# Rank-32 mixing done pair by pair with four stacked copies, and the first dense tile rounded inside the attention steps

## The chip, the core and the metric

The kernel runs on one core of a Trainium2 chip. The metric is the device time of one execution in microseconds (us). Five engines of the core work side by side, each through its own list of instructions, and meet only at semaphores that the program sets and waits for: TensorE (PE; its weight loads are listed as PEld), VectorE (DVE), ScalarE (ACT), GpSimd (POOL) and SyncE (SP), which here only issues DMAs.

## The reference

Three stages follow one another. The first is attention over 4 batches and 8 heads of 576 tokens and 64 features, in two forms that are added: a pooled one (groups of 4 tokens averaged) and a local one (tokens less than 4 apart). The second mixes tokens through a rank-32 product and adds a hidden layer of 2048. The third is a gated layer of 1024 with a convolution over three tokens.

```python
out = repeat(sm_attn(q_d, k_d, v_d), 4) + local_attn(q, k, v)     # q_d, k_d, v_d: means over 4 tokens
x = out.transpose(0, 2, 1, 3).reshape(4, 576, 512)
h = x.transpose(0, 2, 1) @ U @ V                # U: 576 x 32, V: 32 x 576: the mixing
u = x + h.transpose(0, 2, 1)
x = u + maximum(u @ w_ch1, 0) @ w_ch2           # 512 -> 2048 -> 512
h = maximum(x @ w_in, 0)                        # 512 -> 1024
conv = sum(conv_w[k] * shifted(h, k) for k in range(3))
y = (h * sigmoid(conv)) @ w_out                 # 1024 -> 512
```

## The kernel before

Attention goes by **pairs**: two heads make 128 features, so there are 16 pairs, four of them to a batch. The loop over n = 0 to 15 is a software pipeline written out by hand for every engine. In step n TensorE makes the local scores of pair n (`local_scores`, L445 and L451), turns the exponentials of pair n-2 (`transposes`, L481 and L471), makes the pooled scores of pair n (`pooled_scores`, L464), the outputs of pair n-2 (`output_step`: L471, L501, L511), and turns the finished pair n-3 into token rows (`tokens`, L521). DVE finds maxima and sums and adds the two outputs into `xt` (`store_pair`, L925), ACT takes exponentials and copies out of PSUM, POOL normalises and splits weights. Nothing is scheduled by a tool: the order of the calls is the order on each engine, and `wait_ge` holds an engine, with all that is queued behind it, until a semaphore has reached a count.

**The mixing** has two halves. `mix_down` (L533) multiplies the token rows `xq` by `um`, which is U; each of its five products has 128 token rows as the stationary operand's rows and 32 columns of `um` moving, and leaves the pair's features on the partitions. When the four pairs of a batch are done, `copy_zt` (DVE, L933) copies the sums twice over, `turn_z` (PE, L540) turns them, `round_z` (ACT, L766) rounds them to the fast format fp32r and `residual_z` (DVE, L937) takes the rounding error of the second copy, so that `z4` holds high parts on partitions 0 to 31 and low parts on 32 to 63. `mix_up` (L551 and L552) multiplies that by V, rounded (`vm_hi`) and its error (`vm_lo`), one product for each, and `add_mix` (DVE, L943) adds each piece of 288 tokens to `xt`. There are 32 pieces: 4 batches, 4 groups of features (c), 2 halves of the tokens (s). A batch is mixed in the steps of the next batch; the last batch is mixed after the loop.

**The dense part** goes through the tokens in five tiles of 462 or 460 columns. `round_x` (ACT, L770) and `residual_x` (DVE, L949) split a tile into high and low parts; `hidden` (PE, L435 to L437, twelve products) makes one of 16 hidden chunks, `relu` (ACT) and `residual_h` (DVE) split it, and `add_chunk` adds its product with `w_ch2`. The first five chunks of tile 0 are put between the last attention steps; `add_chunk(0, 0)` waits until all of the mixing is stored (`u_stored`).

`W_ORDER` lists the 256 KB weight slots in the order in which SP loads them and POOL splits them; `SPLIT_AT` names the steps n in which POOL splits one inside the loop. The names that the change touches most:

```python
z4 = sb("z4", [2 * RANK, 2, DM], F32R, stack=att)
um = sb("um", [128, TB, 2 * RANK], stack=att)
vm = sb("vm", [2 * RANK, SEQ], stack=att)
sd = ps[0:GH, 2:4, 0:2 * GROUPS]         # pooled scores: banks 2 and 3 of PSUM
slots = ps[:, 4:6, :]                    # turned tiles: banks 4 and 5
```

Of the kernel before, what the change touches and what calls it, by code (L numbers as in the profile page):

```python
# [42 lines left out]
DM = HEADS * HD  # L43
# [18 lines left out]
SPLIT_AT = (4, 6, 8, 10, 12, 14)  # L62
LAST_OF = {PAIRS * b + PAIRS - 1: b for b in range(BATCH)}
W_ORDER = ([("w1", m) for m in range(6)] + [("w2", 0), ("w2", 1), ("w1", 6), ("w2", 2), ("w1", 7), ("w2", 3)]
# [5 lines left out]
def build(nc, qk_t, v_win, v_grp, u_mix, v_mix, w_slots, conv_w, out):  # L70
    with ExitStack() as ctx:
# [39 lines left out]
        xq = sb("xq", [128, 2, TB, 128], stack=att)  # L111
        zt = sb("zt", [128, KC, 2, RANK], stack=att)
        um = sb("um", [128, TB, 2 * RANK], stack=att)
        vm = sb("vm", [2 * RANK, SEQ], stack=att)
        vm_hi = sb("vm_hi", [2 * RANK, SEQ], F32R, stack=att)
        vm_lo = sb("vm_lo", [2 * RANK, SEQ], F32R, stack=att)
        z4 = sb("z4", [2 * RANK, 2, DM], F32R, stack=att)
        idf = sb("idf", [128, 128], stack=att)
# [11 lines left out]
        recd = sb("recd", [GH, 2, 4], stack=att)  # L130
        att.close()
# [23 lines left out]
        vm_lo_made = sem("vm_lo_made")  # L155
# [29 lines left out]
        zt_made = sem("zt_made")  # L185
        z_ready = sem("z_ready")
# [39 lines left out]
        zt_ps = ps[:, 7, 384:384 + KC * RANK].rearrange("p (c r) -> p c r", c=KC)  # L226
# [4 lines left out]
        def z_ps(b):  # L231
            return ps[0:2 * RANK, 7 if b == BATCH - 1 else 4, :]

        def u_bank(b, c, s):

            if b < BATCH - 2 or (b == BATCH - 2 and c == 0):
                return 4
            if b == BATCH - 2:
                return {(1, 0): 6, (1, 1): 6, (2, 0): 4, (2, 1): 5, (3, 0): 6, (3, 1): 4}[c, s]
            return 4 + (2 * c + s) % 4  # L240

        def u_ps(b, c, s):
            return ps[:, u_bank(b, c, s), 0:TN]
# [32 lines left out]
        def _(sp):  # L276
# [34 lines left out]
            for n in range(RING, NP):  # L311
                load_qk(n)
                load_vg(n)
                load_vw(n)
                if n in (8, 10):
                    load_stage(n // 2)
            sp.dma_start(taps[:], conv_w).then_inc(taps_loaded, 16)
            for n in range(6, len(W_ORDER)):
                load_stage(n)
# [12 lines left out]
        def _(pool):  # L332
# [73 lines left out]
            for n in range(6, 2 * MC):  # L406
# [23 lines left out]
        def _(pe):  # L430
# [58 lines left out]
            def local_output(n):  # L489
# [5 lines left out]
                if n - 2 in LAST_OF or n - 3 in LAST_OF:  # L495
                    pe.wait_ge(zt_made, LAST_OF[n - 2 if n - 2 in LAST_OF else n - 3] + (n - 3 in LAST_OF))
# [27 lines left out]
            def mix_down(n):  # L524
                pe.wait_ge(xq_ready, n + 1)
                pe.wait_ge(pair_stored, min(n + 2, NP))
                if n == 0:
                    pe.wait_ge(um_loaded, 16)
                elif n % PAIRS == 0:
                    pe.wait_ge(zt_made, n // PAIRS)  # L530
# [6 lines left out]
            def turn_z(b):  # L537
                pe.wait_ge(zt_made, b + 1)
                for c in range(KC):
                    last = t.transpose(z_ps(b)[:, c * 128:(c + 1) * 128], zt[:, c, :, :], idf[:])  # L540
                last.then_inc(z_ready, 1)

            def mix_up(b, c, s, stored):

                pe.wait_ge(zlo_ready, b + 1)
                pe.wait_ge(vm_lo_made, 1)
                if stored:
                    pe.wait_ge(u_stored, stored)
                zc = z4[:, b % 2, c * 128:(c + 1) * 128]
                tok = slice(s * TN, (s + 1) * TN)  # L550
                t.matmul(u_ps(b, c, s), zc, vm_lo[:, tok], start=True, stop=False)  # L551
                t.matmul(u_ps(b, c, s), zc, vm_hi[:, tok], start=False, stop=True).then_inc(u_ready, 1)  # L552
# [15 lines left out]
            def add_chunk(tile, m):  # L568
# [4 lines left out]
                if m == 0:  # L573
                    if tile == 0:
                        pe.wait_ge(u_stored, 2 * KC * BATCH)
# [17 lines left out]
            def output_step(n, up=None, turn=None):  # L593

                first = 8 * up[0] + 2 * up[1] if up else 0
                if turn is not None:
                    pe.wait_ge(plt_ready, n + 1)
                    turn_z(turn)
                elif up:
                    pe.wait_ge(plt_ready, n + 1)  # L600
                    mix_up(*up, 0, first)
                second_transposes(n)
                if n >= 2:
                    mix_down(n - 2)
                local_output(n)
                if up and turn is not None:
                    pe.wait_ge(zlo_ready, turn + 1)
                    mix_up(*up, 0, first)
                elif up:
# [504 lines left out]
```

## Time and profile before

| | |
|---|---|
| three runs | 770.94, 773.4 (median), 778.93 us |
| profiled execution | 775.61 us, span 773.8 us, mean granted TensorE clock 0.978 |
| TensorE busy | 752.3 us (97% of the span) |
| VectorE, ScalarE, GpSimd busy | 308.7, 231.6, 170.0 us |
| DMA | 37.97 MB, most of it in the first 140 us |

The span runs from the first to the last instruction; the execution has 1.8 us around it. A granted clock of 1.00 in a stretch is 2.4 GHz for TensorE, and 0.50 is 1.2 GHz. A row of the timeline merges like instructions: its first number is the start of the first, its second the time from there to the end of the last, as modelled. An fp32 product is two instructions in the trace, so the five products of `mix_down` are ten.

### The profile page before, as it was taken

How to read it: one execution, taken by the hardware profiler on the slowest of the kernel's cores; microseconds unless marked ns; L12 is line 12 of the kernel's file. 1: busy time of each engine (PE TensorE's matmuls, PEld its weight loads, DVE VectorE, ACT ScalarE, POOL GpSimd, SP SyncE). 2: the span in 40 equal slices, each digit the busy share in tenths (PEclk: the TensorE clock that was granted, in tenths of full speed). 3: DMA queues.
4: the chain of work that ended last, by engine and by line, in shares of the span. 5: the costliest groups of instructions: out<-in, count | busy, mean ns of one | idle time of the engine just before them, and what ended most of it. 6: DMA issues, size and time to landing. Idle time of an engine off the chain costs nothing. (4 is left out here: it accounts for less than half of the span.)

```text
span 773.8 us, 12177 instructions
## 1 busy us (share of the span) xinstructions
PE 752.3 (97%) x4989; PEld 658.1 (85%) x4989; DVE 308.7 (40%) x547; ACT 231.6 (30%) x520; POOL 170.0 (22%) x219
## 2 busy tenths in 40 slices
PE   6999999899999999999999999999989999999998
PEld 4787877778888888888888888888878888888887
DVE  6778876441113111221122112211058392929281
ACT  3465545311111111211121112011136372727271
POOL 5567756619600000000000001433200000000000
PEclk8599999999999999999999999999999999999999
DMA  9546434204300000000000000111000101010101
GB/s 251 181 133 192 156 129 141 78 27 136 110 1 0 1 1 1 0 1 1 1 1 0 1 1 15 54 55 42 0 1 1 49 1 50 1 49 1 50 1 49
DMA packets 16166, 37.97 MB, mean 49 GB/s; under 512 B 1968, under 2 KB 4656, under 8 KB 16112
## 3 DMA queue, kind: packets, MB, share of 16 engines
q1 hardware_dynamic: 16112, 37.20, 15.2%
q8 instruction: 40, 0.66, 0.3%
q14 instruction: 14, 0.11, 0.0%
HBM read 32.47 MB, written 4.72 MB: 48 GB/s over the span
## 5 line engine op out<-in xcount | busy, mean ns | idle before, releaser
L956 DVE SCALAR_TENSOR_TENSOR h_lo<-ps,h_hi 128x462 fp32r<-128x462 f32 (+1 forms) x80 | 51.1, 639 | 320.9 <-ACT h_hi L778 320.9
L778 ACT ACTIVATE h_hi<-ps 128x462 fp32r<-128x462 f32 (+1 forms) x80 | 44.6, 557 | 351.9 <-PE ps L437 351.9
L435 PE MATMUL ps<-x_hi,wa_a 128*128 128x462 f32 (+1 forms) x320 | 120.5, 377 | 3.8 <-DVE x_lo L949 3.7
L435 PE MATMUL ps<-h_hi,wb 128*128 128x462 f32 (+1 forms) x320 | 119.9, 375 | 1.0 <-DVE xt L943 1.0
L436 PE MATMUL ps<-x_lo,wa_a 128*128 128x462 f32 (+1 forms) x320 | 120.0, 375 | 0.0
L437 PE MATMUL ps<-x_hi,wa_a 128*128 128x462 f32 (+1 forms) x320 | 119.8, 374 | 0.0
L437 PE MATMUL ps<-h_hi,wb 128*128 128x462 f32 (+1 forms) x320 | 119.7, 374 | 0.0
L436 PE MATMUL ps<-h_lo,wb 128*128 128x462 f32 (+1 forms) x320 | 119.0, 372 | 0.0
L387 POOL CAST wa_a<-stage 128x512 fp32r<-128x512 f32 x16 | 10.2, 638 | 290.9 <-PE ps L437 290.9
L435 PEld LDWEIGHTS ps<-x_hi,wa_a 128*128 128x128 f32 x320 | 60.8, 190 | 13.2 <-issue 4.1
L435 PEld LDWEIGHTS ps<-h_hi,wb 128*128 128x128 f32 x320 | 60.7, 190 | 7.8 <-issue 1.2
L436 PEld LDWEIGHTS ps<-x_lo,wa_a 128*128 128x128 f32 x320 | 60.9, 190 | 7.0
L437 PEld LDWEIGHTS ps<-h_hi,wb 128*128 128x128 f32 x320 | 60.5, 189 | 7.3
L436 PEld LDWEIGHTS ps<-h_lo,wb 128*128 128x128 f32 x320 | 60.7, 190 | 7.0
L437 PEld LDWEIGHTS ps<-x_hi,wa_a 128*128 128x128 f32 x320 | 60.6, 189 | 6.9
L435 PE MATMUL ps<-g_hi,wa_b 128*128 128x462 f32 (+1 forms) x160 | 59.7, 373 | 0.0
L437 PE MATMUL ps<-x_hi,wa_b 128*128 128x462 f32 (+1 forms) x160 | 59.5, 372 | 0.0
L436 PE MATMUL ps<-g_lo,wa_b 128*128 128x462 f32 (+1 forms) x160 | 59.5, 372 | 0.0
L435 PE MATMUL ps<-x_hi,wa_b 128*128 128x462 f32 (+1 forms) x160 | 59.5, 372 | 0.0
L436 PE MATMUL ps<-x_lo,wa_b 128*128 128x462 f32 (+1 forms) x160 | 59.5, 372 | 0.0
L437 PE MATMUL ps<-g_hi,wa_b 128*128 128x462 f32 (+1 forms) x160 | 59.4, 372 | 0.0
L425 POOL COPY hh<-hh 128x2 f32<-128x2 f32 x32 | 6.0, 187 | 141.7 <-ACT hh L830 141.7
(100 smaller groups left out, 1096.9 us busy)
## 6 DMA issues: line engine op xcount, KB each, us to landing
stage<-w_slots SPq DMA_DIRECT2D x48, 256.0 KB, 2.7
qk<-qk_t SPq DMA_DIRECT2D x16, 586.0 KB, 6.1
vw<-v_win SPq DMA_DIRECT2D x16, 320.0 KB, 3.1
vg<-v_grp SPq DMA_DIRECT2D x16, 288.0 KB
out_t<-ostage SPq DMA_DIRECT2D x12, 231.0 KB, 2.0
out_t<-ostage SPq DMA_DIRECT2D x4, 230.5 KB, 2.0
out_t<-ostage SPq DMA_DIRECT2D x4, 230.0 KB, 2.0
um<-u_mix SPq DMA_DIRECT2D x1, 160.0 KB, 13.2
```

Source lines behind the costliest of these rows:

```text
L387: g.tensor_copy(slot[:, 0, :], stage[:, n % STAGES, :]).then_inc(hi_split, 1)
L425: g.tensor_copy(hh[:, t % 2, j, 0:2], hh[:, (t - 1) % 2, j, TILES[t - 1]:TILES[t - 1] + 2]).then_inc(carry_ready, 1)
L435: t.matmul(dst, w_lo, a_hi, start=start, stop=False)
L436: t.matmul(dst, w_hi, a_lo, start=False, stop=False)
L437: return t.matmul(dst, w_hi, a_hi, start=False, stop=stop)
L778: a.activation(h_hi[:, m % 4, 0:TILES[tile]], h_ps(m, TILES[tile]), ACT.Relu).then_inc(hhi_ready, 1)
L956: v.scalar_tensor_tensor(h_lo[:, m % 4, 0:w], h_ps(m, w), 0.0, h_hi[:, m % 4, 0:w].bitcast(F32), ALU.max, ALU.subtract).then_inc(hlo_ready, 1)
```

## The change

The mixing is done for each pair as soon as its token rows are there. `um` now carries U four times and is the stationary operand of `mix_down`; the token rows move, 128 columns of them. So the sums come out already turned, four copies of 32 rows each on the 128 partitions, in columns 384 to 511 of bank 2 (bank 6 for the last two pairs). `copy_zt` and `turn_z` are gone. `round_z` and `residual_z` run once for each pair, on 128 columns. `vm4` holds V four times: rounded, error, rounded, error; with `z4` as high, high, low, low, one product of 128 rows makes a whole piece where two of 64 rows did. Since the sums share bank 2 with the pooled scores, `pooled_scores(n)` now waits for `residual_z(n-4)`, and on DVE `residual_z(n-4)` stands between `local_maxima(n)` and `pooled_maxima(n)`.

Pair n-4 is mixed in step n, so after the loop only pairs 12 to 15 are left. `round_x` and `residual_x` of tile 0 are done one group of features at a time in steps 12 to 15. Eight weight slots are split in the loop (`SPLIT_AT` had six steps), all of them `w1`, and POOL's wait for the end of the mixing moves from slot `w1` 9 to `w1` 12. `um` and `vm` are twice as large in memory and in their DMAs.

```diff
-SPLIT_AT = (4, 6, 8, 10, 12, 14)
+SPLIT_AT = (2, 4, 6, 8, 10, 12, 13, 14)
+COPIES = 4
-W_ORDER = ([("w1", m) for m in range(6)] + [("w2", 0), ("w2", 1), ("w1", 6), ("w2", 2), ("w1", 7), ("w2", 3)]
+W_ORDER = ([("w1", m) for m in range(8)] + [("w2", m) for m in range(4)]
...
+        um = sb("um", [128, TB, COPIES * RANK], stack=att)
+        vm = sb("vm", [COPIES * RANK, SEQ], stack=att)
+        vm4 = sb("vm4", [COPIES * RANK, SEQ], F32R, stack=att)
+        z4 = sb("z4", [COPIES * RANK, 2, 128], F32R, stack=att)
...
+        def z_ps(n):
+            return ps[:, 2 if n < NP - 2 else 6, 384:512]
+
+        def u_ps(n, s):
+            bank = {(NP - 2, 0): 7, (NP - 1, 0): 5, (NP - 1, 1): 7}.get((n, s), 4)
+            return ps[:, bank, 0:TN]
...
-                if W_ORDER[n] == ("w1", 9):
-                    pool.wait_ge(u_stored, 2 * KC * BATCH)
+                if W_ORDER[n] == ("w1", 12):
+                    pool.wait_ge(u_stored, 2 * NP)
...
             def pooled_scores(n):
                 pe.wait_ge(qk_pooled, n + 1)
                 if n >= 1:
                     pe.wait_ge(dexp_ready, n)
+                if n >= 4:
+                    pe.wait_ge(zlo_ready, n - 3)
...
             def mix_down(n):
                 pe.wait_ge(xq_ready, n + 1)
-                pe.wait_ge(pair_stored, min(n + 2, NP))
...
+                pe.wait_ge(dexp_ready, min(n + 4, NP))
...
-                    last = t.matmul(zt_ps[:, n % PAIRS, :], xq[0:rows, n % 2, blk, :], um[0:rows, blk, 0:RANK],
+                    last = t.matmul(z_ps(n), um[0:rows, blk, :], xq[0:rows, n % 2, blk, :],
                                     start=blk == 0, stop=blk == TB - 1, skip_group_check=True)
...
+            def mix_up(n, s):
+                pe.wait_ge(zlo_ready, n + 1)
+                pe.wait_ge(vm_made, 2)
+                t.matmul(u_ps(n, s), z4[:, n % 2, :], vm4[:, s * TN:(s + 1) * TN], start=True,
+                         stop=True).then_inc(u_ready, 1)
...
+            for n in (NP - 2, NP - 1):
+                mix_down(n - 2)
+                transposes(n)
+                output_step(n)
+                pe.wait_ge(u_stored, 2 * (n - 2) + 2)
+                tokens(n - 1)
...
+                hidden(0, n - NP + 3)
             mix_down(NP - 2)
             tokens(NP - 1)
+            hidden(0, 3)
+            mix_up(NP - 2, 0)
             mix_down(NP - 1)
+            mix_up(NP - 2, 1)
             hidden(0, 4)
+            mix_up(NP - 1, 0)
+            pe.wait_ge(u_stored, 2 * NP - 3)
+            mix_up(NP - 1, 1)
...
+                if n >= NP - KC:
+                    act.wait_ge(u_stored, 2 * KC)
+                    round_x(0, (n - NP + KC,))
...
                 if n == 1:
                     dve.wait_ge(vm_hi_made, 1)
-                    v.tensor_tensor(vm_lo[:], vm[:], vm_hi[:].bitcast(F32), ALU.subtract).then_inc(vm_lo_made, 1)
+                    for low in (slice(RANK, 2 * RANK), slice(3 * RANK, 4 * RANK)):
+                        v.tensor_tensor(vm4[low, :], vm[low, :], vm4[low, :].bitcast(F32),
+                                        ALU.subtract).then_inc(vm_made, 1)
                 if n >= 2:
                     store_pair(n - 2)
+                if n >= NP - KC:
+                    residual_x(0, 0, (n - NP + KC,))
```

On TensorE a step from the second batch on reads as follows before (step 10; `mask` and `idb` start the local scores, `plt` and `pdt` are turned exponentials, `vw` and `vd` are values):

```order
L445 MATMUL ps<-mask,idb 128x320 x2
L451 MATMUL ps<-qk 58x64 x20
L481 MATMUL ps<-idf,pl 128x122 x5
L471 MATMUL ps<-idf,pd 72x72 x4
L464 MATMUL ps<-qkd 72x144 x4
L551 MATMUL ps<-vm_lo,z 128x288
L552 MATMUL ps<-vm_hi,z 128x288
L471 MATMUL ps<-idf,pd 72x72 x4
L533 MATMUL ps<-um,xq 128x32 x5
L501 MATMUL ps<-plt,vw 64x58 x20
```

Here the mixing products stand one after another in twos, and `mix_down` stands behind the transposes.

On TensorE the same step after the change, in the new file's line numbers (L434 to L440 are the local scores, L524 `mix_down`, L455 `pooled_scores`, L531 `mix_up`):

```order
L434 MATMUL ps<-mask,idb 128x320 x2
L440 MATMUL ps<-qk 58x64 x20
L524 MATMUL ps<-xq,um 128x128 x5
L472 MATMUL ps<-idf,pl 128x122 x5
L462 MATMUL ps<-idf,pd 72x72 x4
L455 MATMUL ps<-qkd 72x144 x4
L531 MATMUL ps<-vm,z 128x288
L462 MATMUL ps<-idf,pd 72x72 x4
L490 MATMUL ps<-plt,vw 64x58 x20
L531 MATMUL ps<-vm,z 128x288
```

`mix_down` has moved ahead of the transposes, its moving operand has 128 columns for 32, and a piece of the mixing is one product.

On DVE the maxima and the sums of the last step of the loop, before (L889 and L893 are `local_maxima`, L899 and L901 `pooled_maxima`, L943 `add_mix`, L906 to L911 the sums and reciprocals):

```order
L889 TENSOR_REDUCE nmaxl<-ps 128x10 [waits sl_ready]
L893 TENSOR_TENSOR pl<-ps,nmaxl 128x2x5x64 [waits pt_ready,lmax_ready]
L899 TENSOR_REDUCE ps<-ps 72x2x2 [waits sd_ready]
L901 TENSOR_SCALAR biasd<-ps 72x4 [waits dmax_ready]
L943 TENSOR_TENSOR xt<-ps,xt 128x288 [waits u_ready]
L906 TENSOR_REDUCE suml<-pl 128x10 [waits lexp_ready]
```

Here nothing parts the local from the pooled maxima.

On DVE the same place after the change, from the end of the step before it (L884 is `store_pair`, L905 `residual_x`, L892 `residual_z`):

```order
L884 TENSOR_TENSOR xt<-ps,odt 128x344
L905 TENSOR_TENSOR x_lo<-xt,x_hi 128x462 [waits xhi_ready]
L848 TENSOR_REDUCE nmaxl<-ps 128x10 [waits sl_ready]
L852 TENSOR_TENSOR pl<-ps,nmaxl 128x2x5x64 [waits pt_ready,lmax_ready]
L892 TENSOR_TENSOR z<-ps,z 64x128 [waits zhi_ready]
L858 TENSOR_REDUCE ps<-ps 72x2x2 [waits sd_ready]
L860 TENSOR_SCALAR biasd<-ps 72x4 [waits dmax_ready]
L899 TENSOR_TENSOR xt<-ps,xt 128x288 [waits u_ready]
```

`residual_z` now stands between the two maxima in every step from n = 4, and `residual_x` ahead of the local maxima after steps 12, 13 and 14.

## Rows read from the trace of the kernel before

**Rows 1.** Busy time by stretch: start, loop from step 5, end of attention, dense part.

```profile
0.00:43.60 43.60, 36.15 (x466) 25.97 (x467) 29.71 (x61) 18.20 (x60) 24.88 (x39) 0.73 0.65 194
43.60:131.10 87.50, 84.35 (x1424) 69.69 (x1422) 70.54 (x150) 49.01 (x156) 58.13 (x57) 0.98 0.51 164
131.10:171.50 40.40, 35.72 (x284) 28.85 (x282) 18.45 (x36) 11.11 (x22) 17.02 (x18) 0.99 0.17 53
171.50:774.00 602.50, 596.10 (x2820) 533.55 (x2820) 189.96 (x302) 153.25 (x282) 69.99 (x108) 0.99 0.07 22
```

**Rows 2.** The same columns for the first loads and the stretches at half clock.

```profile
5.00:22.00 17.00, 11.32 (x172) 7.27 (x172) 13.04 (x24) 6.07 (x21) 11.17 (x14) 0.76 1.00 276
14.00:37.80 23.80, 21.45 (x272) 16.84 (x273) 17.34 (x36) 11.02 (x37) 15.83 (x15) 0.50 0.64 194
106.10:109.50 3.40, 3.40 (x53) 2.73 (x50) 1.64 (x3) 0.69 (x1) 2.65 (x3) 0.50 0.79 276
171.00:174.40 3.40, 2.91 (x8) 2.57 (x9) 0.34 (x1) 0.00 (x0) 2.83 (x4) 0.50 0.01 3
```

**Rows 3.** TensorE timeline (start, length, what): the starts of two successive steps.

```profile
115.46 0.43 PE L445 MATMUL ps<-mask,idb 128*128 128x320 bf16 x2
...
123.31 0.43 PE L445 MATMUL ps<-mask,idb 128*128 128x320 bf16 x2
```

**Rows 4.** Timeline of step 14: DVE without a wait, and the pooled scores.

```profile
114.70 1.34 DVE L885 TENSOR_REDUCE qkd<-qk 128x288 f32<-128x1152 f32 x1
...
117.46 0.71 PE L464 MATMUL ps<-qkd 64*72 64x144 f32 x8
...
120.81 0.22 DVE L911 RECIPROCAL recl<-safel 128x10 f32<-128x10 f32 x1
```

**Rows 5.** Groups by shape, first 200 us: count | busy us, mean ns | idle before.

```profile
L533 PE MATMUL ps<-um,xq 128*128 128x32 f32 x128 | 16.4, 272 | 0.0
...
L943 DVE TENSOR_TENSOR xt<-ps,xt 128x288 f32<-128x288 f32 x32 | 13.7, 452 | 15.9 <-PE ps L552 15.8
...
L521 PE MATMUL ps<-idf,xt 128*128 128x128 f32 x64 | 11.0, 296 | 1.6 <-DVE xt L943 1.6
...
L949 DVE TENSOR_TENSOR x_lo<-xt,x_hi 128x462 fp32r<-128x462 f32 x4 | 4.4, 1147 | 0.0
...
L937 DVE TENSOR_TENSOR z<-ps,z 32x512 fp32r<-32x512 f32 x4 | 2.7, 683 | 3.1 <-ACT z L766 3.0
```

**Rows 6.** DMA issues: count, KB each, us from issue to landing.

```profile
vm<-v_mix SPq DMA_DIRECT2D x1, 144.0 KB, 13.4
```

**Rows 7.** Timeline of ACT, DVE and TensorE in step 2.

```profile
19.61 0.67 ACT L792 CAST vm_hi<-vm 64x576 fp32r<-64x576 f32 x1 [2.12 <-DMA vm<-v_mix]
...
20.31 0.78 DVE L985 TENSOR_TENSOR vm_lo<-vm,vm_hi 64x576 fp32r<-64x576 f32 x1 [1.70 <-ACT vm_hi L792]
...
23.37 0.38 ACT L748 COPY pdt<-ps 72x288 f32<-72x288 f32 x1
...
24.11 1.23 PE L511 MATMUL ps<-pdt,vd 72*64 72x144 f32 x8
```

**Rows 8.** TensorE timeline from the last step to the first `add_chunk`.

```profile
130.55 0.76 PE L521 MATMUL ps<-idf,xt 128*128 128x128 f32 x5
...
144.41 0.69 PE L481 MATMUL ps<-idf,pl 122*128 122x122 f32 x5
...
151.03 0.46 PE L435 MATMUL ps<-x_hi,wa_a 128*128 128x462 f32 x1
...
153.64 1.31 PE L533 MATMUL ps<-um,xq 128*128 128x32 f32 x10
...
154.89 0.77 PE L521 MATMUL ps<-idf,xt 128*128 128x128 f32 x5
...
171.49 0.72 PE L435 MATMUL ps<-h_hi,wb 128*128 128x462 f32 x1 [0.96 <-DVE xt L943]
```

**Rows 9.** DVE timeline just ahead of that.

```profile
168.33 3.01 DVE L943 TENSOR_TENSOR xt<-ps,xt 128x288 f32<-128x288 f32 x8 [1.65 <-PE ps L552]
```

More of the change, by code:

```diff
@@ L314, in _ @@
                 load_vw(n)
-                if n in (8, 10):
-                    load_stage(n // 2)
+                if n in (6, 8, 10, 12):
+                    load_stage(n // 2 + 1)
             sp.dma_start(taps[:], conv_w).then_inc(taps_loaded, 16)
-            for n in range(6, len(W_ORDER)):
+            for n in range(8, len(W_ORDER)):
                 load_stage(n)
@@ L405, in _ @@
             pool.wait_ge(sd_ready, NP)
-            for n in range(6, 2 * MC):
+            for n in range(8, 2 * MC):
                 if W_ORDER[n] == ("w2", 8):
@@ L525, in mix_down @@
                 pe.wait_ge(xq_ready, n + 1)
-                pe.wait_ge(pair_stored, min(n + 2, NP))
                 if n == 0:
                     pe.wait_ge(um_loaded, 16)
-                elif n % PAIRS == 0:
-                    pe.wait_ge(zt_made, n // PAIRS)
+                pe.wait_ge(dexp_ready, min(n + 4, NP))
+                if n >= NP - 2:
+                    pe.wait_ge(pair_stored, NP)
+                    pe.wait_ge(zlo_ready, n)
                 for blk in range(TB):
                     rows = rows_of(blk)
-                    last = t.matmul(zt_ps[:, n % PAIRS, :], xq[0:rows, n % 2, blk, :], um[0:rows, blk, 0:RANK],
+                    last = t.matmul(z_ps(n), um[0:rows, blk, :], xq[0:rows, n % 2, blk, :],
                                     start=blk == 0, stop=blk == TB - 1, skip_group_check=True)
                 last.then_inc(z_added, 1)
[L537 to L552, printed above, removed]
+            def mix_up(n, s):
[3 more added lines that the diff above has]
+                         stop=True).then_inc(u_ready, 1)
             def hidden(tile, m):
@@ L592, in _, with output_step @@
             pe.wait_ge(consts_made, 5)
-            def output_step(n, up=None, turn=None):
-                first = 8 * up[0] + 2 * up[1] if up else 0
-                if turn is not None:
+            def output_step(n):
+                if n >= 2:
                     pe.wait_ge(plt_ready, n + 1)
[L598 to L601, printed above, removed]
+                    mix_up(n - 2, 0)
                 second_transposes(n)
+                local_output(n)
                 if n >= 2:
[L604 to L609, printed above, removed]
-                    mix_up(*up, 1, first + 1)
+                    pe.wait_ge(u_stored, 2 * (n - 2) + 1)
+                    mix_up(n - 2, 1)
                 pooled_output(n)
-                if up and turn is not None:
-                    mix_up(*up, 1, first + 1)
             for n in range(NP):
                 local_scores(n)
+                if n >= 4:
+                    mix_down(n - 4)
                 if n >= 2:
@@ L780, in _ @@
             for n in range(NP):
+                if n >= 4:
+                    round_z(n - 4)
                 if n >= 2:
@@ L783, in _ @@
                 local_exponentials(n)
-                if n >= 8 and n % KC == 0:
-                    round_z(n // KC - 2)
                 if n >= 2:
@@ L928, in store_pair, with residual_z, add_mix, residual_x @@
                 last.then_inc(pair_stored, 1)
[L930 to L945 removed]
+            def residual_z(n):
+                dve.wait_ge(zhi_ready, n + 1)
+                low = slice(2 * RANK, 4 * RANK)
+                v.tensor_tensor(z4[low, n % 2, :], z_ps(n)[low, :], z4[low, n % 2, :].bitcast(F32),
+                                ALU.subtract).then_inc(zlo_ready, 1)
+            def add_mix(n, s):
+                dve.wait_ge(u_ready, 2 * n + s + 1)
+                at = n // PAIRS * XB + s * TN
+                tok = xt[:, n % PAIRS, at:at + TN]
+                v.tensor_tensor(tok, u_ps(n, s), tok, ALU.add).then_inc(u_stored, 1)
+            def residual_x(tile, rounds, chunks=range(KC)):
                 w = TILES[tile]
[L947 removed]
+                for k in chunks:
                     dve.wait_ge(xhi_ready, rounds * KC + k + 1)
```

172 lines of the change are left out of this document (48 added, 124 removed).

## The prediction, made before the changed kernel ran

> **What bounds the kernel now.** I read the busy time by stretch first [rows 1]. From 171.5 us to the end TensorE is busy 596 of 602.5 us; the change adds or takes no work there, so those 602.5 us stay, except for a little clock at their start. What can move lies in three stretches: the start (43.6 us), eleven steps of the loop (87.5 us) and the end of attention (40.4 us). The granted clock comes next [rows 2]: TensorE ran at 1.2 GHz from 14 to 37.8 us, from 106.1 to 109.5 and from 171.0 to 174.4 us, and at 2.4 GHz otherwise. The first spell began when TensorE stood waiting for data in the loading of the first pairs; the last began after the last mixing products and a wait for DVE's additions.
>
> In the loop a step with mixing takes 123.31 - 115.46 = 7.85 us [rows 3]. TensorE is busy in 96% of that stretch, DVE in 81% [rows 1]. So TensorE leads, but DVE is not far behind, and this is what decides the change. At the end of attention TensorE is busy 35.7 of 40.4 us: work, and some 5 us of waits.
>
> **Start, +1.5 us.** `um` and `vm` grow by 160 and 144 KB, 311 kB in all, while the DMA engines are fully busy at 276 GB/s [rows 2, 6]: 1.1 us. The load of `vm` is waited for: ACT idles 2.12 us for it and starts to round it at 19.61 us [rows 7]. On DVE one subtraction of 0.78 us becomes two, since both errors have the same length and lie on two sets of partitions. So DVE comes to the maxima of step 2 about 1.1 + 0.75 = 1.85 us later. Behind them wait the exponentials and, in order on ACT, the copy of 23.37 us, and for that copy the pooled output. TensorE ran it at 24.11 us, 0.35 us after the copy was done [rows 7], so 1.5 us come through. TensorE runs at 1.2 GHz then without slack. If the clock comes back at the same moment as now, half of that is won back (0.8); if it comes back later, the start costs 3.
>
> **Step 4, +0.5 us.** It lies in the first stretch and gets its first mixing products and the new wait.
>
> **Steps 5 to 15, +2.0 us.** There are two cycles to compare. TensorE's: the mixing loses two products of 64 rows in a step, and what stays fits partly into the wait for ACT's copy; I take 7.85 - 0.35 = 7.5 us. `mix_down` itself I price at no change, and this is the largest bet. Before, ten passes with 128 stationary columns and 32 moving ones take 1.31 us [rows 8], so (1.31 - 0.27)/9 = 0.115 us from one to the next [rows 5]. Now 128 columns move. The nearest row with 128 stationary and 128 moving columns of fp32 is the transposes of `tokens`: five in 0.76 us [rows 8], (0.76 - 0.30)/4 = 0.115 us each [rows 5]. The same, so I take zero. The upper bound comes from the pooled scores: eight passes of 144 columns in 0.71 us, two side by side on halves of the rows [rows 4], so at most 0.18 us for 144 columns; 96 more columns cost at most 0.12 us a pass, 1.2 us a `mix_down`.
>
> DVE's cycle: without any wait it goes from `pool_qk` at 114.70 us to the end of the reciprocals at 120.81 + 0.22 us: 6.33 us. The second addition follows, 0.45 us [rows 4, 5], of which some 0.4 count because the next one starts early. Then comes what is new. `residual_z` reads 128 columns: from 512 columns in 0.683 and 288 in 0.452 us [rows 5] that is 1.03 ns a column and so 0.29 us. And DVE can't go on after it: the pooled maxima wait for the pooled scores (0.71 us [rows 4]), which now wait for `residual_z`; with some 0.05 us for each of the two signals DVE stands still 0.8 us in every step. Sum: 6.33 + 0.4 + 0.29 + 0.8 = 7.8 us. That is longer than TensorE's 7.5, so DVE becomes the bound: eleven steps take 86 us.
>
> In steps 12, 13 and 14 `residual_x` stands on this cycle. Its four instructions took 1.147 us on average [rows 5], so 3 x 1.1 = 3.2 us (2.6 if POOL does not get in the way). ACT's part, under 0.6 us, lies beside. Loads of q and k that now have a weight slot ahead of them in steps 6 to 12 may add 0.3 us. So 89.5 us where there were 87.5. The old 87.5 contain 3.4 us at half clock, worth 1.7.
>
> **End of attention, -9.1 us.** From `tokens(12)` at 130.55 to the first `add_chunk` at 171.49 us there were 40.9 us [rows 8]. The new list on TensorE, with lengths from rows: `tokens` 154.89 to the next product, 0.7. One `hidden` 151.03 to 153.64, 2.61. The block for a pair (transposes, outputs, mixing, tokens; 144.41 to 151.03) 6.62, which has in it the wait for ACT's copy and one `mix_down`, as the new block has, less two products of 0.14: 6.34. Last, `mix_down` 1.25. In order: tokens 0.7; hidden 2.6, and 0.5 of waiting for the last part of `residual_x`, which follows `store_pair` on DVE; block 6.3; hidden 2.6; block 6.3; hidden 2.6; mix_down 1.25; tokens 0.7; hidden 2.6; a mix_down between two pieces 1.7; hidden 2.6; two pieces, about 0.35 until they are out, two additions of 0.45 and the signal, 1.3. Sum 31.8 us, 9.1 less. What goes: three of the four `hidden` waits for `residual_x`, two `turn_z` with their waits, ten of eighteen pieces, and the eight additions that took 3.0 us at the end [rows 9]. POOL must have split the weights in time: five `hidden` need only slots that are now split in the loop, and after it POOL stands ahead of where it stood, since its wait for the end of mixing comes three `w1` slots later. I cost that at nothing; if that cover is gone, a slot is two instructions of POOL, and `add_chunk` waits for it in the open.
>
> **Clock at the dense part's start, -1.7 us.** The spell from 171.0 to 174.4 us [rows 2] came after eighteen mixing products and the wait. Now two products and about 1 us of waiting stand there. I expect no spell; 3.4 us at half rate were worth 1.7.
>
> **Sum.** 1.5 + 0.5 + 2.0 - 9.1 - 1.7 = -6.8, so 775.6 - 6.8 = 768.8 us for the execution that was profiled. It lies 2.2 us above the median of 773.4, and it has two late spells of half clock (3.4 us together) which the 770.94 run may well not have. So from the median I take off less, some 5.4: **768 us**, 0.7% faster. About 1% (7.7 us) is what a measurement here can tell from no change.
>
> **Rivals.**
>
> *The moving columns are paid for, and it ends slower.* If weight load and product of one fp32 pass don't overlap, `mix_down` costs up to 1.2 us more. In the loop its end gates `round_z` and `residual_z`; DVE reaches the latter some 0.3 us after it could start, so 0.9 us a step come through, 9.9 us; at the end all of it, 4 x 1.2 = 4.8. That gives 768 + 14.7 = 783 us, slower by 1.2%. It decides from about 0.6 us extra, a `mix_down` of 1.9 us: 11 x 0.3 + 4 x 0.6 = 5.7 eats the gain. Against it: the transposes [rows 5, 8], whose loads and products do overlap at these very sizes, though they are another kind of pass. The Trainium skill (TensorE: Matmul & The Clock Gate, Part 3: Packing small matmuls — row/col tiling) speaks for it: a weight load runs beside a product in flight only where the two use different row groups, and here both use all rows. By that rule the 0.115 us were load and 32 columns in a row, and the sum would end near this rival's; the transposes' row does not agree with it. 0.15.
>
> *DVE's new stop is hidden, and it gains more.* If `pooled_scores` in practice finds `residual_z` done, TensorE's 7.5 us rule: 0.3 x 11 = 3.3 us less, 764.7 us. For it: my two cycles lie only 4% apart. Against: the order on DVE leaves nothing between `residual_z` and the pooled maxima. 0.2.
>
> *The clock takes it back.* TensorE now stands still for over 1 us in steps 13 to 15, waiting for DVE, as it did just ahead of the spell of 106.1 us. Two spells more, or one and a later rise in the start, cost 3.4 us: 771.5 us. 0.2.
>
> *The end doesn't shrink.* Another wait takes the place of the removed ones there, on weights or on ACT, whose list now has `relu` and `round_z` ahead of the copies. Half the 9.1 us: 772.5 us. 0.05.
>
> **Chances and range.** The forecast has 0.4, the rivals 0.15, 0.2, 0.2 and 0.05. Single runs lay 8 us apart, so the faster side of 765.7 us gets 0.3 of the forecast's 0.4, 0.8 of the second rival's 0.2 and little else: 0.3. Above 781 us lies about half of the first rival: 0.07. The range goes from 761.5, the second rival with the start at its cheap end, to 778, with half of the first rival's price.
>
> **What the new profile should show.** `mix_down`: ten passes in about 1.3 us; 2 us or more proves the first rival. Steps 7.8 us apart, near 8.9 after 12, 13 and 14, with DVE at 90% there and `pooled_scores` waiting for `residual_z`; 7.5 proves the second. `vm` rounded at about 20.7 us. 32 us from `tokens(12)` to the first `add_chunk`, and clock 1.00 after it. What would make me wrong: a wait that I don't see in the order, above all on ACT after the loop, or weights that come late in the first tile.

## The result and the profile after

The changed kernel takes **765.3 us** (median of four executions, 763.16 to 766.77) where the kernel before took 772.2 (769.79 to 778.93) beside it: a ratio of 0.990, interval 0.9855 to 0.9946. A second set gave 764.3 against 770.6 us, 0.9905 (0.9871 to 0.9938). The forecast was 768.

The profiled execution took 765.08 us, with a span of 763.3. Its busy time by stretch, cut as in [rows 1] at the start of step 5, at `tokens(12)` and at the first `add_chunk` (width, then PE, PEld, DVE, ACT and POOL busy, granted clock, DMA share, GB/s), with the stretches that answer to [rows 2]:

```profile
0.00:40.80 40.80, 30.62 (x468) 21.89 (x469) 31.52 (x62) 18.27 (x61) 24.89 (x40) 0.83 0.68 214
40.80:130.40 89.60, 85.42 (x1405) 68.13 (x1403) 76.63 (x169) 52.24 (x168) 60.61 (x59) 1.00 0.49 166
130.40:162.30 31.90, 29.52 (x250) 25.16 (x251) 10.59 (x25) 9.95 (x22) 21.27 (x23) 1.00 0.22 75
162.30:763.30 601.00, 594.83 (x2820) 532.47 (x2820) 189.95 (x302) 153.15 (x282) 62.18 (x100) 1.00 0.06 20
...
11.90:17.90 6.00, 5.31 (x63) 4.04 (x65) 5.14 (x11) 2.28 (x9) 5.17 (x6) 0.50 1.03 314
21.30:28.10 6.80, 4.14 (x67) 2.97 (x64) 6.46 (x14) 2.72 (x11) 2.55 (x3) 0.51 0.25 74
162.00:168.00 6.00, 5.68 (x27) 5.14 (x28) 0.81 (x2) 0.56 (x1) 5.76 (x7) 1.00 0.41 136
```

The end of attention takes 31.9 us, VectorE is busy 86% of the loop where it was 81%, and after 29 us the clock is 1.00 throughout. But the start can't be read off this execution: its first local scores stand at 5.63 us and its half clock comes in two spells, from 11.2 to 18.0 and from 21.4 to 28.2 us, where the profile of before had 6.90 and 14 to 37.8 [rows 2]. The profile of the second set (the changed kernel, unaltered) has the start of before, with first scores at 6.90 and half clock from 14 to 37.7 us. So that one is set against [rows 1] and [rows 8]:

```profile
0.00:44.30 44.30, 36.86 (x468) 26.25 (x469) 31.87 (x62) 18.40 (x61) 25.82 (x40) 0.73 0.60 197
44.30:133.50 89.20, 85.51 (x1405) 68.09 (x1403) 76.56 (x169) 52.00 (x168) 60.73 (x59) 1.00 0.52 167
133.50:165.40 31.90, 29.51 (x250) 25.16 (x250) 10.63 (x26) 10.00 (x22) 21.26 (x23) 1.00 0.26 76
165.40:766.60 601.20, 594.83 (x2820) 532.46 (x2820) 189.92 (x302) 153.11 (x282) 62.21 (x100) 1.00 0.07 20
```

| stretch, cut at the starts in the timelines | before | changed, second set | difference | predicted |
|---|---|---|---|---|
| to step 5 | 43.63 | 44.31 | +0.7 | +2.0 |
| steps 5 to 15, to `tokens(12)` | 86.92 | 89.25 | +2.3 | +2.0 |
| to the first `add_chunk` | 40.94 | 31.89 | -9.05 | -9.1 |
| to the end of the span | 602.31 | 601.15 | -1.2 | -1.7 |
| sum | 773.8 | 766.6 | -7.2 | -6.8 |

TensorE in the first profile (start, length, what, idle time ahead): an ordinary step with the weight load of `tokens`, the pooled scores of a late step, and the end of attention.

```profile
81.40 0.43 PE L434 MATMUL ps<-mask,idb 128*128 128x320 bf16 x2
...
82.48 1.57 PE L524 MATMUL ps<-xq,um 128*128 128x128 f32 x10
...
85.05 0.71 PE L455 MATMUL ps<-qkd 64*72 64x144 f32 x8
...
88.79 0.50 PEld L510 LDWEIGHTS ps<-idf,xt 128*128 128x128 f32 x5 [0.34 <-DVE xt L899]
88.79 0.76 PE L510 MATMUL ps<-idf,xt 128*128 128x128 f32 x5
89.40 0.43 PE L434 MATMUL ps<-mask,idb 128*128 128x320 bf16 x2
...
109.58 0.71 PE L455 MATMUL ps<-qkd 64*72 64x144 f32 x8 [0.62 <-DVE z L892]
...
130.42 0.77 PE L510 MATMUL ps<-idf,xt 128*128 128x128 f32 x5 [0.18 <-DVE xt L899]
...
136.97 0.40 PE L531 MATMUL ps<-vm,z 128*128 128x288 f32 x1 [0.73 <-ACT plt L703]
...
162.32 0.45 PE L424 MATMUL ps<-h_hi,wb 128*128 128x462 f32 x1 [0.88 <-DVE xt L899]
```

VectorE, same profile: the ordinary step, and `residual_x` after step 12.

```profile
84.60 0.29 DVE L892 TENSOR_TENSOR z<-ps,z 64x128 fp32r<-64x128 f32 x1
85.80 0.76 DVE L858 TENSOR_REDUCE ps<-ps 72x4 f32<-72x576 f32 x1 [0.90 <-PE ps L455]
...
88.34 0.40 DVE L899 TENSOR_TENSOR xt<-ps,xt 128x288 f32<-128x288 f32 x1
...
106.89 0.63 DVE L905 TENSOR_TENSOR x_lo<-xt,x_hi 128x462 fp32r<-128x462 f32 x1
```

Steps are 89.40 - 81.40 = 8.00 us long (7.85 in [rows 3]) and 8.54 to 8.55 after steps 12 and 13; one step (8.58 us in the first profile, 8.82 in the second) is longer because VectorE's `pool_qk` waits for q and k. VectorE has one pause in a step, the 0.90 us that it stands before the pooled maxima, right behind `residual_z`. TensorE's products have no listed wait in the ordinary step, only the weight load of `tokens` is held, 0.34 us, by the second addition; in the late steps the products wait 0.62 us for `residual_z` and 0.18 for the second addition, which comes straight behind the reciprocals. So in the late steps VectorE leads without doubt. In the ordinary step both engines look full, and the trace alone doesn't say which of them sets the 8.00 us. `mix_down` went from 1.36 to 1.57 us.

### The profile page after: what moved, and what is told of

Same layout as the page of the kernel before. It is cut to its first block and busy times, and to the rows that moved or that the text cites. A ratio compares the mean times of both kernels' runs of the same rounds, so it can differ in the third digit from the quotient of the medians.

```text
span 763.3 us, 12099 instructions
## 1 busy us (share of the span) xinstructions
PE 740.4 (97%) x4941; PEld 647.6 (85%) x4941; DVE 308.7 (40%) x556; ACT 233.6 (31%) x532; POOL 168.9 (22%) x219
```

## The experiments

All ratios are to the kernel before, run beside them. In the diffs only the core is shown.

### What sets the step

**32 of 128 columns in `mix_down`.** Three quarters of the mixing are left out.

```diff
-    last = t.matmul(z_ps(n), um[0:rows, blk, :], xq[0:rows, n % 2, blk, :],
+    last = t.matmul(z_ps(n)[:, 0:32], um[0:rows, blk, :], xq[0:rows, n % 2, blk, 0:32],
```

> The changed kernel, but mix_down moves only 32 of the 128 token-row columns (the other 96 columns of the sums are zeros set once at the start, so three quarters of the mixing are left out). Theory: the step is set by VectorE with its stop for the pooled scores, so the ten passes fall from 1.57 to about 1.35 us and the step stays at 8.0 us; only the end of attention, which has four mix_down in the open, gets 0.9 us shorter. 764.4 us where the changed kernel has 765.3. Rival: TensorE's own work sets the step, and the wider mix_down is why it takes 8.0 us; then steps fall to 7.78 us, 11 x 0.22 = 2.4 us more, 762 us. If the passes stay at 1.57 us the moving columns were not the reason for their length.

```profile
88.15 0.43 PE L434 MATMUL ps<-mask,idb 128*128 128x320 bf16 x2
...
89.23 1.41 PE L524 MATMUL ps<-xq,um 128*128 128x32 f32 x10
...
91.79 0.71 PE L455 MATMUL ps<-qkd 64*72 64x144 f32 x8 [0.23 <-DVE z L893]
...
96.14 0.43 PE L434 MATMUL ps<-mask,idb 128*128 128x320 bf16 x2
```

TensorE, same view. The ten passes take 1.41 instead of 1.57 us, and the step stays at 7.99 us: what TensorE saves it waits for `residual_z`, 0.23 us. So TensorE's work does not set the step, and 96 columns cost 0.16 us in ten passes. The end took 34.3 us from `tokens(12)` to `add_chunk`, with a spell of half clock from 145.0 to 151.9 us in it; less half of that spell it would be 30.9, an estimate, so the 0.9 us may be there. The times don't show it. Three executions took 766.4 to 767.0 us at a mean clock of 0.984, and the changed kernel 766.8 at the same clock; the ratio of 0.992 (0.9856 to 0.9987) rests on these three. The other five took 779.6 to 783.4 us at 0.956 to 0.961, a clock that no execution of another kernel here had. So this experiment is read from its rows.

**The stop taken away by another order.**

```diff
-    return ps[:, 2 if n < NP - 2 else 6, 384:512]
+    return ps[:, 7 if n < NP - KC else 2 if n < NP - 2 else 6, 384:512]
...
     local_scores(n)
+    pooled_scores(n)
     if n >= 4:
         mix_down(n - 4)
     if n >= 2:
         transposes(n - 2)
-    pooled_scores(n)
...
     local_maxima(n)
-    if n >= 4:
-        residual_z(n - 4)
     pooled_maxima(n)
     if n >= 4:
+        residual_z(n - 4)
```

> The changed kernel, but the sums of pairs 0 to 11 lie in bank 7, pooled_scores no longer waits for residual_z and stands ahead of mix_down on TensorE, and residual_z follows the pooled maxima on VectorE. Nothing is left out. Theory (VectorE's stop sets the step): without its 0.9 us VectorE needs 7.1 us, TensorE becomes the bound with about 7.8 us, and residual_x no longer shows, so steps take 7.8 us, also after 12, 13 and 14 (8.54 before): 8 x 0.2 + 3 x 0.74 = 3.8 us less, 761.5 us. Rival (TensorE sets the step): steps stay at 8.0 us, only the three late ones fall to it, 1.6 us less, 763.7 us. Second rival: the wait only moves, because mix_down now waits for store_pair to leave bank 7; steps of 8.0 us or more and no gain.

```profile
85.86 0.44 PE L434 MATMUL ps<-mask,idb 128*128 128x320 bf16 x2
...
86.94 0.71 PE L453 MATMUL ps<-qkd 64*72 64x144 f32 x8
...
90.81 0.40 PE L532 MATMUL ps<-vm,z 128*128 128x288 f32 x1 [0.73 <-ACT plt L704]
...
94.36 0.43 PE L434 MATMUL ps<-mask,idb 128*128 128x320 bf16 x2
```

773.2 us, ratio 1.000 (0.9972 to 1.0029): the whole gain is gone. The second rival had this outcome, but not its cause. VectorE no longer stops ahead of the pooled maxima, but steps take 8.50 us. The pooled scores had stood between the transposes and the first mixing product and had covered ACT's copy of `plt`; moved ahead, they leave TensorE waiting 0.73 us for it. The wait that the second rival named, on bank 7, is not there. In step 14 the wait for `plt` is 1.15 us, half clock follows from 126.1 to 133.0 us, and the step takes 11.06. An ordinary step also gives an estimate of TensorE's own work: 8.50 - 0.73 = 7.77 us.

**The stop filled instead.** TensorE's order stays.

```diff
     if n >= 4:
         residual_z(n - 4)
+    if n >= 5 and n + 1 < NP:
+        pool_qk(n + 1)
     pooled_maxima(n)
     if n >= 4:
         add_mix(n - 4, 0)
-    local_reciprocals(n)
+    local_sums(n)
     if n >= 4:
         add_mix(n - 4, 1)
+    local_reciprocals(n)
-    if n + 1 < NP:
+    if n < 5:
         pool_qk(n + 1)
```

> The changed kernel with VectorE's stop filled: from step 5 on pool_qk(n+1) stands between residual_z and the pooled maxima, the second add_mix comes right behind the local sums, and the queue of SP loads the values of a pair one step later, so that q and k of the next pair come sooner. TensorE's order is untouched, so the pooled scores go on covering ACT's copy. Theory (VectorE with its stop sets 8.0 us, TensorE's own work is under 7.8): steps of 7.8 to 7.85 us, 8.5 us no longer after steps 12 and 13, and the one step of 8.58 us that waited for q and k is gone: 10 x 0.15 + 0.6 + 1.1 = 3.2 us less, 762 us. Rival (TensorE sets 8.0 us): ordinary steps stay at 8.0 us, 1.7 us less, 763.6 us. Second rival: the later exponentials or a stop of TensorE for the additions take its place, 8.0 us or more.

VectorE, the same place, and `residual_x` after step 12:

```profile
77.59 0.82 DVE L850 TENSOR_REDUCE nmaxl<-ps 128x10 f32<-128x640 f32 x1 [0.56 <-PE ps L442]
...
79.36 0.29 DVE L896 TENSOR_TENSOR z<-ps,z 64x128 fp32r<-64x128 f32 x1
79.69 1.35 DVE L846 TENSOR_REDUCE qkd<-qk 128x288 f32<-128x1152 f32 x1
81.07 0.76 DVE L860 TENSOR_REDUCE ps<-ps 72x4 f32<-72x576 f32 x1
...
109.20 1.31 DVE L909 TENSOR_TENSOR x_lo<-xt,x_hi 128x462 fp32r<-128x462 f32 x1 [0.74 <-ACT x_hi L733]
```

Ordinary steps take 7.85 us, as the theory said: VectorE with its stop set 8.00 us, and behind it stands TensorE at 7.85, for whose local scores VectorE now waits 0.56 us. But after steps 12 and 13 they take 9.12 us, since VectorE now reaches `residual_x` before ACT's rounding is done (0.74 us) and the subtraction takes 1.31 instead of 0.63 us. What seven steps of 7.85 us win, the two late ones give back: 766.6 us, 0.994 (0.9906 to 0.9972).

### What shortened the end

**The kernel before with the rounding in its steps, and the changed kernel without it** (the second diff is the first one reversed).

```diff
+    if n >= NP - KC:
+        act.wait_ge(u_stored, 2 * KC)
+        round_x(0, (n - NP + KC,))
...
+    if n >= NP - KC:
+        residual_x(0, 0, (n - NP + KC,))
```

> The kernel before with one part of the change alone: round_x and residual_x of the first dense tile in steps 12 to 15. Theory: VectorE waits over 1 us in each of these steps before, so they stay at 7.85 us, and the end loses the waits of the first hidden for residual_x, 1.6 us, at most 3 us with the store_pair that stood behind it: 770.5 us where the kernel before has 772.2; the half-clock spell at 171 us stays, since the eighteen mixing products stay. Rival: the rounding is what shortened the end, and the mixing little of it: 5 us or more gone from tokens(12) to the first add_chunk (40.9 us), 767 us.

> The changed kernel with round_x and residual_x of the first tile in a lump after the loop, as before. Theory: steps after 12 to 14 fall from 8.54 to 8.0 us (1.6 us less), and the end grows by the waits of the first hidden, 1.6 to 3.3 us: 0 to 1.7 us in all, 765.3 to 767 us; about seven of the nine microseconds at the end come from the mixing. Rival: the rounding is most of the end's gain, which grows by 5 us or more: 769 us.

From `tokens(12)` to `add_chunk`, read from the timelines and corrected by half the length of the spells of half clock in it (an estimate, which takes all of that time for TensorE's work):

| | measured | half clock in it | at full clock |
|---|---|---|---|
| before | 40.9 | 0.5 | 40.7 |
| before, rounded in the steps | 42.1 | 6.9 | 38.7 |
| changed, rounded at once | 36.5 | 3.4 | 34.8 |
| changed | 31.9 | 0 | 31.9 |

So the rounding is worth 2.0 us alone and 2.9 with the mixing, and the pair-by-pair mixing 5.9 to 6.8: the theory. Without it TensorE waits again in the first `hidden`, and VectorE's four subtractions take 1.11 us each (TensorE's timeline, and VectorE's groups from 131 to 138 us, with count, busy time and mean):

```profile
134.68 0.45 PE L424 MATMUL ps<-x_hi,wa_a 128*128 128x462 f32 x1 [2.02 <-DVE x_lo L904]
...
137.19 0.76 PE L424 MATMUL ps<-x_hi,wa_a 128*128 128x462 f32 x1 [0.74 <-DVE x_lo L904]
```

```profile
L904 DVE TENSOR_TENSOR x_lo<-xt,x_hi 128x462 fp32r<-128x462 f32 x4 | 4.2, 1110 | 0.9 <-ACT x_hi L731 0.9
```

The late steps of that kernel take 7.99 us, so the rounding costs 3 x 0.55 us there. The times: 772.0 us, 0.9975 (0.9942 to 1.0008), for the first, no change that can be measured, and 768.6 us, 0.9935 (0.9894 to 0.9977), for the second. I had said that the spell at 171 us belongs to the eighteen products and would stay in the first; it did not: its profile has half clock from 106.7 to 113.6 and from 144.3 to 151.2 us and 1.00 from 169 to 175.

**The first two `hidden` in halves.** What is left at the end are the two waits for ACT's copy. ACT's `relu` goes behind `copy_transposed` there, and VectorE's `residual_z` ahead of `residual_h`.

```diff
-    hidden(0, 0)
     for n in (NP - 2, NP - 1):
+        hidden(0, n - NP + 2, (0, 1))
         mix_down(n - 2)
         transposes(n)
+        hidden(0, n - NP + 2, (2, 3))
         output_step(n)
```

> The changed kernel with each of the first two hidden products cut in two halves after the loop: one ahead of mix_down and the transposes, one behind them, where TensorE waits 0.73 us for ACT's copy. Theory: what is left in the end of attention besides work is these two waits and 0.18 us for the last residual_x, so tokens(12) to the first add_chunk takes 30.3 instead of 31.9 us, 763.7 us. Rival: the wait moves behind the second transposes or to the additions, since ACT and VectorE get the relu of the chunk at the busiest place; no gain.

`add_chunk` comes 29.68 us after `tokens(12)` instead of 31.90, so 2.2 us are gone where the theory had 1.6. It went by the waits of the products. The weight loads were held longer in the changed kernel: 0.42 us by the last `residual_x` and twice 0.90 by the copy, 2.22 together. The weight loads in the first profile of the changed kernel (the second wait for the copy is the same at 146.16 us), then the products here, without these waits:

```profile
133.12 0.19 PEld L424 LDWEIGHTS ps<-x_hi,wa_a 128*128 128x128 f32 x1 [0.42 <-DVE x_lo L905]
...
136.97 0.19 PEld L531 LDWEIGHTS ps<-vm,z 128*128 128x128 f32 x1 [0.90 <-ACT plt L703]
```

```profile
129.85 0.76 PE L510 MATMUL ps<-idf,xt 128*128 128x128 f32 x5 [0.17 <-DVE xt L900]
...
135.28 0.29 PE L531 MATMUL ps<-vm,z 128*128 128x288 f32 x1
...
159.53 0.45 PE L424 MATMUL ps<-h_hi,wb 128*128 128x462 f32 x1 [0.87 <-DVE xt L900]
```

764.0 us, 0.990 (0.9863 to 0.9936): the medians can't tell this kernel from the changed one, since they hang on the clock. Executions at equal mean clock can: 762.4 us at 0.989, where the changed kernel took 763.5 to 764.8, and 760.2 to 760.9 at 0.991, where it took 763.2 and 763.5.

### What the start costs

**The rounding of `vm` two steps later.**

```diff
-    if n == 1:
+    if n == 3:
```

> The changed kernel with the rounding of vm and its two residuals moved from step 1 to step 3 on ACT and VectorE. Theory of the prediction: they cost the start 1.5 us, so the fourth local scores start about 18.4 us after the first and the time is 1.5 us less, 763.8 us. Rival, after the runs so far, in which the same start took from 18.55 to 20.05 us: the start is set by the arrival of the first loads and the clock of that execution, and nothing changes within 0.5 us.

The fourth local scores come 16.7 us after the first, earlier than in any run above, and then the same two subtractions stand in the way of step 4 (VectorE, and TensorE behind it):

```profile
30.08 2.94 DVE L939 TENSOR_TENSOR vm<-vm 32x576 fp32r<-32x576 f32 x2
```

```profile
35.94 1.24 PE L455 MATMUL ps<-qkd 64*72 64x144 f32 x8 [3.08 <-DVE z L892]
```

Half clock follows the wait, from 35.6 to 45.9 us, and the step takes 14.35 us in all. 768.1 us, 0.996 (0.9934 to 0.9983). Both theories fall: the two instructions are felt, on either side.

**They go to GpSimd,** which idles there.

```diff
+    if n == 1:
+        pool.wait_ge(vm_hi_made, 1)
+        for low in (slice(RANK, 2 * RANK), slice(3 * RANK, 4 * RANK)):
+            g.tensor_tensor(vm4[low, :], vm[low, :], vm4[low, :].bitcast(F32),
+                            ALU.subtract).then_inc(vm_made, 1)
```

> The changed kernel with the two residuals of vm on GpSimd, which idles 5 us there, behind its work for pair 1, instead of VectorE. Theory: on VectorE the two stand ahead of the maxima of step 2 and cost 2.0 to 2.9 us wherever they are put (moved to step 3 they only moved the wait), so without them the way from the third to the fourth local scores falls from 10.4 to 11.9 us to about 8.5 us, and nothing later pays for it: 1.5 to 2.5 us less, 763 to 764 us. Rival: the loads of q and k set the start, TensorE just waits for them in the next step: no change within 0.5 us.

VectorE goes on to the maxima at once, and GpSimd has the two done before anyone asks. VectorE in the second profile of the changed kernel, then VectorE and GpSimd (with its next row) here:

```profile
18.57 2.85 DVE L939 TENSOR_TENSOR vm<-vm 32x576 fp32r<-32x576 f32 x2
21.45 0.82 DVE L848 TENSOR_REDUCE nmaxl<-ps 128x10 f32<-128x640 f32 x1
```

```profile
18.68 0.79 DVE L857 TENSOR_REDUCE nmaxl<-ps 128x10 f32<-128x640 f32 x1
```

```profile
21.87 2.87 POOL L396 TENSOR_TENSOR vm<-vm 32x576 fp32r<-32x576 f32 x2
24.82 1.26 POOL L364 TENSOR_TENSOR pl<-pl,recl 128x640 f32<-128x640 f32 x1
```

The maxima of step 2 come 2.8 us sooner, the fourth local scores 1.3 us, and step 5 starts at 39.67 instead of 44.31 us. But here half clock lasts from 14.3 to 27.9 us, there from 14 to 37.7. Ten microseconds less of it are some 5 us, an estimate, so this pair can't price the edit. The first profile of the changed kernel can: it has as much half clock, 13.7 us, and needs 35.2 us from its first local scores to step 5, where this one needs 32.8. That leaves 2.4 us. The times agree: 760.9 us, 0.987 (0.9835 to 0.9905), is 3.3 us under the unaltered changed kernel of the same set, and at a mean clock of 0.991 two executions took 760.9 and 761.0 us where the changed kernel took 763.2 and 763.5.

### The clock of each execution, and the better kernels

> The changed kernel once more, unaltered, for its time beside the clock of each execution. Theory: about half of its gain is work and waits (in the runs so far an execution of the kernel before at a mean clock of 0.984 took some 770 us, one of the changed kernel 766.8), the other half comes from fewer spells at half clock: median 765 to 767 us, and at equal mean clock 3 to 4 us under the kernel before. Rival: the gain does not depend on the clock, and the difference is 6 to 7 us at equal clock too.

The shares came out about as expected. Seven executions of the kernel before, over three sets, had a mean clock of 0.989 and took 767.5 to 769.1 us, on average 768.1; four of the changed kernel at 0.989 took 763.5 to 764.8, on average 764.1. At equal clock the change is worth 4.0 us. The other 2 to 3 us go with the clock: ten of the eleven executions of before in this set lie at or under 0.984, and six of seven of the changed kernel at 0.988 to 0.991. Why the changed kernel has the higher clock more often is not shown.

**All three ideas with `vm` in step 3:**

> The changed kernel with the filled stop, the later rounding of vm and the halves of hidden together. Theory: the gains lie in different stretches and add up, 3.2 + 1.6 us and 0 to 1.5 us for vm: 759 to 760.5 us, faster than both kernels. Rival: a shorter attention part brings TensorE's half clock back at another place, 1.7 to 3.4 us: 762 to 764 us.

767.9 us, 0.995 (0.9917 to 0.9976). Loop and end did as alone (7.85 us, 29.63 us), but step 4 took 12.85 us, with a wait of 2.69 us behind the rounding of `vm` and half clock from 35.3 to 42.2 us, and two late steps took 9.12.

**Halves of `hidden`, and the stop filled with `pool_qk` in steps 5 to 12 and with `residual_x` after that.** The order of SP's loads, and in steps 5 to 12 that of the second addition, are those of the run with the filled stop.

```diff
+    if 5 <= n <= NP - KC:
+        pool_qk(n + 1)
+    if n > NP - KC:
+        residual_x(0, 0, (n - 1 - NP + KC,))
     pooled_maxima(n)
```

> The changed kernel with the halves of hidden after the loop and with VectorE's stop filled by pool_qk in steps 5 to 12 and by residual_x of the chunk before in steps 13 to 15 (the last chunk after the loop). Theory: steps of 7.85 us, the later ones 8.0 instead of 8.54 us, no step that waits for q and k: 1.2 + 0.6 + 1.1 us in the loop and 2.2 us at the end, as in the run with the halves alone: 5 us less than the changed kernel, 760 to 761 us. Rival: residual_x beside GpSimd takes 1.1 to 1.3 us instead of 0.63 in its new place, and the late steps keep 8.5 us: 761.5 us.

759.4 us, 0.9855 (0.9823 to 0.9887). Steps take 7.85 us, the late ones 8.12 and 8.04. The rival was right that `residual_x` takes longer there (VectorE's rows), but the stop is long enough for it:

```profile
110.42 1.30 DVE L910 TENSOR_TENSOR x_lo<-xt,x_hi 128x462 fp32r<-128x462 f32 x1
111.75 0.76 DVE L861 TENSOR_REDUCE ps<-ps 72x4 f32<-72x576 f32 x1
```

**The same with `vm` on GpSimd:**

> Filled stop, halves of hidden and the residuals of vm on GpSimd together. Theory: the gains lie in the start, the loop and the end and add up to 6.5 to 7.5 us on the changed kernel: 758 to 759 us. Rival: spells of half clock come in where TensorE now waits, 1.7 to 3.4 us: 761 us.

**758.1 us, 0.982 (0.9785 to 0.9855)**, faster than both kernels and the best here. What `vm` on GpSimd adds to the run before it is less sure: at a mean clock of 0.989 four executions average 758.6 us, and three of that run 759.3. By stretch, cut as above:

```profile
0.00:39.10 39.10, 32.95 (x469) 23.22 (x470) 29.21 (x60) 18.37 (x61) 27.73 (x42) 0.83 0.75 247
39.10:125.60 86.50, 85.13 (x1405) 67.76 (x1402) 78.85 (x169) 52.34 (x168) 60.47 (x59) 1.00 0.49 161
125.60:155.30 29.70, 28.83 (x250) 25.14 (x250) 10.45 (x25) 9.80 (x22) 21.33 (x23) 1.00 0.29 84
155.30:756.40 601.10, 594.83 (x2820) 532.50 (x2820) 189.94 (x302) 153.13 (x282) 62.13 (x100) 1.00 0.07 20
```

In the loop TensorE is now busy 85.1 of 86.5 us.

## Why the prediction was right, point by point

**End of attention, -9.1 us: -9.05.** The list of lengths held nearly row by row, and its small errors cancelled: each block took 6.6 us instead of 6.3, the wait for `residual_x` 0.2 instead of 0.5, and each `tokens` 0.5 instead of 0.7. Two waits of 0.73 us that it held inside the block were real, and the experiment with the halves of `hidden` took them out.

**Steps 5 to 15, +2.0 us: +2.3,** by a sum in which two sizes were off and cancelled. The mechanism was the right one: VectorE's stop behind `residual_z` sets the step (32 columns don't shorten it, filling the stop does). But a step takes 8.00, not 7.8 us: the stop is 0.90, not 0.80, and the rest of VectorE's list 7.10, not 7.02. Over eleven steps that is 2 us more. Against it `residual_x` cost 0.55 us in each of three steps, 1.65 and not 3.2 in all: I had priced it by the mean of a lump beside GpSimd [rows 5], 1.15 us, and in the steps it took 0.63. The difference also hides where the loop won and lost. Before, steps 5 to 7 had no `mix_up` yet and took 7.22 us; now they take 7.99. Steps 12 and 13 took 9.63 and 9.37, with a wait of TensorE of 1.03 us for the second addition and with 3.4 us of half clock; now, in the second profile, they take 7.99 and 8.82.

**Start, +1.5, and step 4, +0.5 us: +0.7 together** in executions with the same start. Both parts of the first were mis-sized. A cost of the larger loads is not to be seen: ACT waited for `vm` until 18.39 us in the first profile and found it in place at 17.30 in the second; in the kernel before it had waited until 19.61 [rows 7]. And the two subtractions took 2.85 us, not 1.5. Together the maxima of step 2 began 0.4 us later than before (21.45 after 21.02 us), not 1.85. The row of 0.78 us [rows 7] was for one instruction, and GpSimd had paid for it: its normalising beside it took 1.66 us, where it takes 1.14 by itself. That this was no small matter shows in the run that moved them to GpSimd.

**Clock at the dense start, -1.7 us: -1.2.** The spell of 171 us is absent in both profiles. The reason that I gave, the eighteen products, is not borne out: the kernel before with its rounding in the steps keeps them and has no spell there either. What places a late spell stays open. Waits of TensorE alone don't tell it: one of 0.73 us at the end of attention had a spell right behind it in the run with 32 columns (145.0 us) and none in the changed kernel, and three of 1.2 us in the late steps of the run with the filled stop had none.

**The median.** 768 against 765.3: between the medians lie 6.8 us, which is my sum as it stood before I took 1.4 us off it, because I thought the two late spells of the profiled execution an exception. A median of before stands low in clock too: of 33 executions in the largest set 21 had a mean clock of 0.980 to 0.984, and nine of the eleven of the changed kernel had 0.987 to 0.991. The rest is that the 773.4 us I started from was the median of three; beside the changed kernel it was 772.2. My sum held 3.4 us of clock (1.7 at the dense start, 1.7 for the spell in the old loop) and 3.4 us of work and waits; at equal clock the change is worth 4.0, and 2 to 3 go with the clock. So the split was about right, but the spells differ from one execution to the next, and that the sum matches the medians so closely is in part luck.

**The rivals.** The moving columns are paid for, but 0.16 us for 96 of them in ten passes, not up to 1.2, and TensorE waits for VectorE anyway. In a row (1.57 - 0.28)/9 = 0.143 us lie between two passes, 0.126 with 32 columns. The rule of the Trainium skill on loads beside products in the same row groups (TensorE: Matmul & The Clock Gate, Part 3: Packing small matmuls — row/col tiling) says that they don't overlap. By it, an estimate at the dense part's 462 columns in 0.21 us, 96 columns would cost 0.04 us a pass and 0.4 in ten; the trace shows less than half of that. The dense part already spoke against it before the change: 596.1 us of products and 533.6 us of weight loads, all on 128 rows, lie in 602.5 us [rows 1], so most of the loads ran beside products. The second rival had the wrong price: with the stop gone TensorE's cycle is 7.85 us, not the 7.5 that I worked out, so a hidden stop would have gained 1.7 and not 3.3 us. The third rival had the wrong sign: the clock gave. The fourth did not come.

## What to carry to other kernels

When a moved instruction makes an engine stop, look for independent work that fits into the stop before the order of the waiting side is changed: `pool_qk` in the stop brought steps from 8.00 to 7.85 us, while the pooled scores put earlier brought 8.50, because they had covered another wait. A price from a row holds with the neighbours of that row, so look at what ran beside it; and where time hangs on the granted clock, compare executions at equal mean clock before a start or an end is explained.

## What the hardware showed unexpectedly

VectorE's subtraction of two operands in SBUF takes 0.63 us for 462 columns in the late steps of the changed kernel, where GpSimd's second addition beside it took 1.03 instead of 0.72; 1.11 on average in the lump beside GpSimd's splitting of weights, whose casts took 1.02 to 1.09 instead of 0.61; and 1.0 to 1.3 in the filled stop. So either of the two may pay. The Trainium skill (SBUF — State Buffer, Who interferes with whom) says that such an instruction and one of GpSimd that reads SBUF shut each other out; the traces agree. The two subtractions for `vm`, on 32 partitions and 576 columns, took 2.0 to 2.9 us together on VectorE, where one on 64 partitions had taken 0.78. In the first profile of the changed kernel the first of them took 1.72 us beside GpSimd's normalising, which kept its 1.14, and the second, with GpSimd idle, 0.76. On GpSimd the two took 2.87 us.

Executions of one and the same kernel differ in the start: half clock from 14 to 37.7 us or in two spells of 6 to 7 us, and first scores between 5.6 and 6.9 us. The kernel before took 766.2 us at a mean clock of 0.993 and 776.7 at 0.971.
